# The state's rotation in a complex-decay attention kernel: halves exchanged by ScalarE, rotated by VectorE behind the next keys

## The chip, the cores and the metric

The kernel runs on one core of one Trainium2 chip. The metric is the device time of one execution in microseconds. Three runs of the kernel before are given with their median, and one more execution was taken with a profile.

## What is computed

Three parts follow each other. The change is in the first:

```python
# attention: batch 4, 8 heads, 768 steps, head width 48
scale = np.minimum(mag, 0.999) / (mag + 1e-06)        # mag = |a|
a_re_n, a_im_n = (a_re * scale, a_im * scale)
for t in range(S):
    new_re = ar * S_re - ai * S_im
    new_im = ar * S_im + ai * S_re
    kv = np.einsum('bhd,bhe->bhde', k[:, :, t], v[:, :, t])
    S_re, S_im = (new_re + kv, new_im)
    y[:, :, t] = np.einsum('bhd,bhde->bhe', q[:, :, t], S_re)
# then: x = y as (3072, 384); a mixture of 8 experts (top 1, hidden 1024)
# with a skip score; then relu(x @ w_in)^2 @ w_out with hidden 2048
```

A complex state S of 48x48 a head decays by a complex factor at each step and takes in the outer product of key and value; the output is the query times its real part.

## The kernel before

**Chunks.** The attention is cut into 24 chunks of 128 steps (NT = 24): four sequences (the batches) of six chunks (NC = 6), one after the other, all 8 heads in each chunk as 4 pairs. Chunk i opens a sequence if i is a multiple of 6 and closes it if i leaves 5. A first stage (up to 150 us) makes running products of the normalized decays, tile `A`. Then comes the loop over chunks, in the functions `chunks()` of each engine, whose order of work is written out by hand; the engines meet by semaphores only. The routing, the experts and the last feed-forward part come behind it: each engine passes `stage2_read`, which waits for the last chunk's logits, so nothing of them starts earlier.

**One chunk.** `Pc` are the running products of the chunk (ScalarE gathers them from `A`, L904). ScalarE and VectorE compute the inverse of their squared size: `psq` (ScalarE, L913), `p2` (VectorE, L1263, written p in the profile, which leaves numbers out of names), `root` and `inv` (ScalarE, L917 and L921), `err` and a step on `inv` (VectorE, L1267, L1271), applied to keys and queries in `divided` (L1280, tile `qk`). `keys` (L1287) and `queries` (L1294) multiply them with `Pc` into `Ku` and `Qu`, each 128x1024 and held once only. SP copies `Ku` and `Qu` with four DMAs each into `Kt` and `Qt` (L540, L529), two buffers each, in which the partitions 0 to 63 hold the real and 64 to 127 the imaginary part. `keys` of the next chunk waits until these DMAs have landed (`s_kr`), since they read `Ku`; `queries` the same (`s_qr`).

**TensorE in chunk i**, in this order: `update` (psD <- vs, KT, L1696: keys times values, and, except in an opening chunk, the old state added by an identity product, psD <- St, L1700; not in a closing chunk), `rows` of chunk i-1 (psX, L1741: output times identity and router weights), `turns` of chunk i+1 (psT, L1683: `Kt` transposed), `carried` (psY <- Qt, St, L1709), `output` (psY <- scm, vs, L1720), `scores` of chunk i+1 (psS <- Qt, Kt, L1732).

**The state bank.** psD holds the new state of all heads, 128 partitions by 2x4x48. It must be multiplied by the complex decay over the stretch to the next chunk's middle, `ends`. `rotated` (from L1338) does that on VectorE: `Z1` is psD times the real part (L1344, one operation), `Z2` is the other half's rows of psD times the imaginary part, with a sign (L1347): two operations of 64 partitions, since the halves change places, row 64 to row 0 and back. `state` (L1355) adds the two into `St`. The update of the next chunk waits until `Z1`, `Z2` and `St` are done (s_z1, s_z2, s_st), since it writes psD again.

**VectorE in chunk i**: `masked` (scm, L1334), `rotated`, `keys(i + 2)`, `state`, `error(i + 3)`, `queries(i + 2)`, `invert(i + 3)`, `divided(i + 3)`, `summed(i + 4)`, and after every sixth chunk a reduction of logits (L1360).

**ScalarE in chunk i**: `columns(i - 1)` (xT, L962 and L963: the output from psY), `invert(i + 3)` (root, inv), `rows(i - 1)` (parts L968, xs L971, from psX), `turned(i + 1)` (KT, L956: psT copied), `further(i + 4)` (Pc), `store(i - 1)` (two DMAs), `squared(i + 4)` (psq).

**SP in chunk i**: `load_v(i + 3)` (vs, L515), `stack_k(i + 2)` (L540), `stack_q(i + 2)` (L529), `load(i + 4)` (qk, L510), and in the chunks 1 to 6 two pieces of `A` each for the last six chunks' decays (`spread`, L548).

Of the kernel before, what the change touches and what calls it, by code (L numbers as in the profile page):

```python
# [9 lines left out]
ALU = mybir.AluOpType  # L10
# [13 lines left out]
E = 8  # L24
# [51 lines left out]
def build(nc, decay, wide, qkh, vh, q, k, v, w_skip, w_gate, w1, w2, w_in, w_out, y):  # L76
    ctx = ExitStack()
    with ctx:
# [233 lines left out]
        s_z1 = sem("s_z1")  # L312
        s_z2 = sem("s_z2")
        s_st = sem("s_st")
        s_xs = sem("s_xs")
# [19 lines left out]

        s_rc = sem("s_rc")
        s_rk = sem("s_rk")
# [354 lines left out]
        def _(gp):  # L692
# [40 lines left out]
            def ends_of(x, wide_, first, n):  # L733

                w = wide_ - PAIRS
                last, lead = x[:, 2 * L + 1, :, 0:w], x[:, L, :, PAIRS:wide_]
                m, q = em[:, :, :, 0:w], 3 * (n // 8)
                if n:
                    gp.wait_ge(s_ends, n)
                gp.tensor_tensor(m[:, 0], last, lead, ALU.mult)  # L740
                gp.tensor_tensor(m[:, 1], last, lead[:, ::-1], ALU.mult).then_inc(s_em, 1)
                gp.wait_ge(s_em, q + 1)
                gp.tensor_tensor(eb[:, 0, 0:w], m[:, 0, 0], m[:, 0, 1], ALU.add).then_inc(s_em, 1)
                gp.tensor_tensor(eb[:, 1, 0:w], m[:, 1, 1], m[:, 1, 0], ALU.subtract).then_inc(s_em, 1)
                gp.wait_ge(s_em, q + 3)
                for h in range(2):
                    for s in range(2):
                        for r in range(2):
                            gp.tensor_scalar(ends[half(r), s, h, first:first + w], eb[half(h), s, 0:w],
                                             -1.0 if s > r else 1.0, None, ALU.mult).then_inc(s_ends, 1)  # L750
                            n += 1
                            gp.wait_ge(s_ends, n)
# [16 lines left out]
            io = dict(allow_small_or_imprecise_dtypes=True)  # L769
            gp.iota(desc[:, :, :], pattern=[[-1, E], [0, NT]], base=E, channel_multiplier=0, **io).then_inc(s_rc, 1)  # L770
            gp.memset(carry[:, :, :], 1.0).then_inc(s_rk, 1)
            gp.wait_ge(s_rk, 1)
            gp.memset(carry[:, :, 0:1], 0.0)
            gp.memset(ltri[:, :], 0.0).then_inc(s_rk, 1)
            gp.wait_ge(s_rk, 2)
            gp.affine_select(out=ltri[:, :], in_=ltri[:, :], compare_op=ALU.is_ge, fill=-1.0,
# [62 lines left out]
        def _(act):  # L839
# [101 lines left out]
            def chunks():  # L941
# [8 lines left out]
                def turned(i):  # L950
# [5 lines left out]
                    act.copy(KT[:, :, :], psT[:, :, :]).then_inc(s_kT, 1)  # L956

                def columns(i):
                    act.wait_ge(s_yy, i + 1)
                    if i >= 1:  # L960
                        act.wait_ge(s_xt, i)
                    act.copy(xT[:, :, 0:L], psY[:, :, 0:L][:, :, ::-1])  # L962
                    act.copy(xT[:, :, L:C], psY[:, :, L:C]).then_inc(s_xT, 1)  # L963
# [19 lines left out]
                for i in range(NT):  # L983
                    if i >= 1:
                        columns(i - 1)
                    if i + 3 < NT:
                        invert(i + 3)
                    if i >= 1:
                        rows(i - 1)
# [136 lines left out]
        def _(dve):  # L1126
# [201 lines left out]
            def chunks():  # L1328
# [9 lines left out]
                def rotated(i):  # L1338
                    cols = slice(i * PAIRS, (i + 1) * PAIRS)
                    dve.wait_ge(s_ends, 16 if i >= DT else 8)  # L1340
                    dve.wait_ge(s_ds, updates(i))
                    if i >= 1:
                        dve.wait_ge(s_st, updates(i - 1))
                    dve.tensor_tensor(Z1[:, :], psDv, bc(ends[:, 0, :, cols], 3, D), ALU.mult).then_inc(s_z1, 1)  # L1344
                    for s in range(2):
                        r = half(1 - s)
                        last = dve.tensor_tensor(Z2[half(s)], psDv[r], bc(ends[r, 1, :, cols], 3, D), ALU.mult)  # L1347
                    last.then_inc(s_z2, 1)

# [18 lines left out]
                for i in range(NT):  # L1368
                    masked(i)
                    if not closes(i):  # L1370
                        rotated(i)
                    if i + 2 < NT:
                        keys(i + 2)
                    if not closes(i):
                        state(i)
                    if i + 3 < NT:
                        error(i + 3)
                    if i + 2 < NT:
                        queries(i + 2)
# [96 lines left out]

            dve.wait_ge(s_rc, 1)
            then(dve.scalar_tensor_tensor(out=w[:, :, :], in0=d[:, :, :], scalar=0.0,
# [3 lines left out]
            then(dve.tensor_tensor(by_expert(oh), desc[:, :, :], bc(mark[:, :], 1, E), ALU.is_equal))  # L1482
            dve.wait_ge(s_rk, 2)
            then(dve.tensor_tensor_scan(line(inc), carry[:, :, :].rearrange("p e t -> p (e t)"), line(oh), 0.0,
                                        ALU.mult, ALU.add))
            then(dve.memset(one_e[:, :], 1.0))

            dve.wait_ge(s_rk, 4)
            dve.wait_ge(s_rank, 1)
# [79 lines left out]
            for n in range(AHEAD):  # L1569
                wi_low(n)  # L1570
            dve.wait_ge(s_rk, 5)
            dve.wait_ge(s_ntile, 1)
# [78 lines left out]
        def _(pe):  # L1651
# [23 lines left out]
            def chunks():  # L1675
# [9 lines left out]
                def update(i):  # L1685
# [3 lines left out]
                    if i >= 1:  # L1689
                        pe.wait_ge(s_z1, updates(i - 1))  # L1690
                        pe.wait_ge(s_z2, updates(i - 1))
                        pe.wait_ge(s_st, updates(i - 1))
# [108 lines left out]
            for n in range(1, 7):  # L1801
                pe.wait_ge(s_r, n)
                spin(1)
            pe.wait_ge(s_rk, 3)
            pe.wait_ge(s_r, 7)
# [167 lines left out]
```

## Time and profile before

| | us |
|---|---|
| median of 3 runs | 926.47 |
| lowest, highest | 923.04, 934.54 |
| the profiled execution | 924.21 |
| its span | 921.6 |
| TensorE matmuls busy | 799.1 (87%) |
| VectorE busy | 627.7 (68%) |
| ScalarE busy | 475.9 (52%) |
| GpSimd busy | 109.1 (12%) |

The span runs from the first to the last instruction of the core; the profiled execution's own time is 2.6 us longer. Times in the trace count from the span's start. The loop over chunks starts on VectorE at 157.2 us (the mask of chunk 0), its last mask starts at 346.1. Busy shares are over the whole span; the loop has shares of its own. In rows, the first number is the start, the second how long the instructions take together, `x2` their number, and in brackets stands how long the engine was idle ahead of them and what ended that.

### The profile page before, as it was taken

The numbers are of one execution on the slowest core, as the hardware profiler recorded it, in microseconds if no ns is written. First come the engines' busy times: TensorE is split into PE (matmuls) and PEld (weight loads), VectorE is DVE, ScalarE is ACT, GpSimd is POOL, SyncE is SP. The second block draws the span as 40 slices with busy tenths as digits, with TensorE's granted clock in tenths as the row PEclk, the third lists the DMA queues.
The fourth block names the chain that finished last, engine by engine and source line by source line (L and its number), as shares of the span: only waits on it lengthen the run. The fifth ranks groups of instructions, "written<-read, shape, count | busy, mean of one in ns | idle before, by whom it ended". The sixth has DMA issues, their size and how long they took to land.

```text
span 921.6 us, 14757 instructions
## 1 busy us (share of the span) xinstructions
PE 799.1 (87%) x4835; PEld 694.0 (75%) x4835; DVE 627.7 (68%) x1107; ACT 475.9 (52%) x801; POOL 109.1 (12%) x154
## 2 busy tenths in 40 slices
PE   3555504989899997799999999999999999999997
PEld 2333304978888896799999988888888888888886
DVE  5999997989999886687888666434444444443433
ACT  8988855776777833455656633333333333332322
POOL 4000002001000001355555500000000000000000
PEclk9995655999999998799999999999999999999999
DMA  8811115687777765978687440200300300000000
GB/s 248 268 23 22 17 21 149 199 239 224 248 246 244 241 204 185 346 279 289 207 273 275 110 64 0 59 11 1 69 1 0 69 1 1 35 1 0 35 1 34
DMA packets 112171, 113.76 MB, mean 123 GB/s; under 512 B 66493, under 2 KB 83670, under 8 KB 111734
## 3 DMA queue, kind: packets, MB, share of 16 engines
q1 hardware_dynamic: 99026, 89.84, 33.2%
q10 hardware_dynamic: 9060, 12.60, 3.9%
q0 software_dynamic: 4032, 10.63, 3.5%
q8 instruction: 31, 0.51, 0.2%
q14 instruction: 22, 0.18, 0.1%
HBM read 73.57 MB, written 17.71 MB: 99 GB/s over the span
## 4 chain that ended last, share of the span: by engine, by line
PE 62%; DVE 2%; DMA 1%; issue 0%; SPq 0%; ACT 0%; POOL 0%; DVEq 0%
PE psD L1831 8%; PE psD L1830 8%; PE psD L1829 8%; PE psT L1829 6%; PE psT L1831 6%; PE psT L1830 6%; PE psS L1830 4%; PE psS L1829 4%; PE psS L1831 4%; PE psY L1831 1%; PE psY L1830 1%; PE psY L1829 1%; DMA xg<-rows,tabi 1%; PE psS L1732 1%; PE psY L1709 0%; PE psX L1741 0%
## 5 line engine op out<-in xcount | busy, mean ns | idle before, releaser
L1629 DVE TENSOR_TENSOR r<-rl 128x512 f32<-128x512 f32 x96 | 66.5, 692 | 133.8 <-ACT rl L1112 133.8
L1112 ACT ACTIVATE rl<-psD 128x512 f32<-128x512 f32 x96 | 57.4, 598 | 189.0 <-PE psD L1831 188.3
L1829 PE MATMUL psD<-xlT_hi,wi_hi 128*128 128x512 f32 x288 | 112.3, 390 | 0.0
L1830 PE MATMUL psD<-xlT_lo,wi_hi 128*128 128x512 f32 x288 | 112.2, 390 | 0.0
L1831 PE MATMUL psD<-xlT_hi,wi_lo 128*128 128x512 f32 x288 | 112.2, 390 | 0.0
L1321 DVE TENSOR_TENSOR h_lo<-r,h_hi 128x512 fp32r<-128x512 f32 x96 | 66.5, 693 | 65.8 <-ACT h_hi L1115 65.8
L1115 ACT CAST h_hi<-r 128x512 fp32r<-128x512 f32 x96 | 59.6, 620 | 74.0 <-DVE r L1629 74.0
L1829 PE MATMUL psT<-h_hi,wo_hi 128*128 128x512 f32 x192 | 74.8, 390 | 0.0
L1830 PE MATMUL psT<-h_lo,wo_hi 128*128 128x512 f32 x192 | 74.8, 390 | 0.0
L1831 PE MATMUL psT<-h_hi,wo_lo 128*128 128x512 f32 x192 | 74.8, 390 | 0.0
L1830 PEld LDWEIGHTS psD<-xlT_lo,wi_hi 128*128 128x128 f32 x288 | 54.1, 188 | 11.2
L1831 PEld LDWEIGHTS psD<-xlT_hi,wi_lo 128*128 128x128 f32 x288 | 54.1, 188 | 11.2
L1829 PEld LDWEIGHTS psD<-xlT_hi,wi_hi 128*128 128x128 f32 x288 | 54.1, 188 | 11.1
L1663 PE MATMUL psT<-sq,ident 128*128 128x288 f32 x56 | 29.4, 706 | 33.4 <-ACT sq L844 30.6
L1732 PE MATMUL psS<-Qt,Kt 128*128 128x128 f32 x384 | 51.0, 288 | 2.7 <-issue 2.1
L1732 PEld LDWEIGHTS psS<-Qt,Kt 128*128 128x128 f32 x384 | 46.4, 198 | 7.3 <-issue 7.3
L1663 PEld LDWEIGHTS psT<-sq,ident 128*128 128x128 f32 x56 | 17.6, 330 | 44.1 <-DVE nrm L1154 17.9
L904 ACT COPY Pc<-A 128x1024 f32<-128x1024 f32 (+2 forms) x27 | 48.1, 1793 | 2.8 <-DVE A L1201 2.1
L1663 PE MATMUL psS<-sq,ident 128*128 128x288 f32 x56 | 28.8, 696 | 21.4 <-ACT sq L844 21.4
L1180 DVE TENSOR_TENSOR tv<-A,X 128x576 f32<-128x576 f32 x57 | 45.0, 789 | 2.8 <-ACT X L872 1.4
L1663 PEld LDWEIGHTS psS<-sq,ident 128*128 128x128 f32 x56 | 17.3, 323 | 33.1 <-ACT sq L844 27.1
L1830 PEld LDWEIGHTS psT<-h_lo,wo_hi 128*128 128x128 f32 x192 | 36.1, 188 | 7.5
(245 smaller groups left out, 2017.0 us busy)
## 6 DMA issues: line engine op xcount, KB each, us to landing
w1r<-in_moe_w SPq DMA_DIRECT2D x9, 1536.0 KB, 7.6
qk<-in_qkh SPq DMA_DIRECT2D x24, 512.0 KB, 4.1
w2r<-in_moe_w SPq DMA_DIRECT2D x8, 1536.0 KB
A<-in_decay SPq DMA_DIRECT2D x16, 576.0 KB, 4.9
Kt<-Ku SPq DMA_DIRECT2D x88, 96.0 KB, 3.3
Qt<-Qu SPq DMA_DIRECT2D x88, 96.0 KB, 2.4
vs<-in_vh SPq DMA_DIRECT2D x24, 256.0 KB, 4.6
rows<-xs ACTq DMA_DIRECT2D x24, 192.0 KB, 3.8
```

The source lines that it names most:

```text
L904: last = act.copy(Pc[:, i % 3].rearrange("p s (c h t) -> p s c h t", c=PAIRS, h=2)[:, :, :, :, t0:t1], pview(i, t0, t1))
L1112: nc.scalar.activation(rl[:, :], bank[4 + n % 2], ACT.Relu).then_inc(s_rl, 1)
L1115: act.copy(h2[0][:, n % RING, :], r2[:, n % 2, :]).then_inc(s_h2h, 1)
L1180: dve.tensor_tensor(tv[:, :, :].rearrange("p w h s c -> p w h (s c)"), bc(chain[:, :, bass.ds(t, 1)].rearrange("p h o s c -> p h (o s c)") ...
L1321: dve.tensor_tensor(out, whole, high.bitcast(F32), ALU.subtract).then_inc(done, 1)
L1629: dve.tensor_tensor(r2[:, n % 2, :], rl[:, :], rl[:, :], ALU.mult).then_inc(s_r2, 1)
L1663: last = pe.matmul(sums[u][:, h].rearrange("p (t c) -> p t c", t=TB), ident[:, :], x[:, :, s], start=(s == 0), stop=(s == 1))
L1732: last = pe.matmul(psS[:, h, c, :], Kt[:, u, h, c, :], Qt[:, u, h, c, :], start=True, stop=True)
L1829: pe.matmul(out, left[0], right[0], start=first, stop=False)
L1830: pe.matmul(out, left[0], right[1], start=False, stop=False)
L1831: return pe.matmul(out, left[1], right[0], start=False, stop=last)
```

## The change

ScalarE copies the two halves of psD, exchanged, into `Z2` (`exchanged`, behind root and inv, ahead of parts and xs). VectorE's `rotated` keeps `Z1`, and a new `crossed` multiplies the whole `Z2` in place by the imaginary part: one operation of 128 partitions where two of 64 were. Both stand behind `keys(i + 2)`, and `state` behind `error(i + 3)`. A new semaphore s_sw tells that the copies are done; Z1 waits for it in place of s_ds, and the next update on TensorE waits for it in place of s_z2. GpSimd writes the sign of `ends` to the other half, and a semaphore of the routing part (s_rc) is merged with another (s_rk).

```diff
+                def exchanged(i):
+                    if closes(i):
+                        return
+                    act.wait_ge(s_ds, updates(i))
+                    if i >= 1:
+                        act.wait_ge(s_st, updates(i - 1))
+                    for s in range(2):
+                        last = act.copy(Z2[half(s)], psDv[half(1 - s)])
+                    last.then_inc(s_sw, 1)
...
                     if i + 3 < NT:
                         invert(i + 3)
+                    exchanged(i)
                     if i >= 1:
                         rows(i - 1)
...
                 def rotated(i):
                     cols = slice(i * PAIRS, (i + 1) * PAIRS)
                     dve.wait_ge(s_ends, 16 if i >= DT else 8)
-                    dve.wait_ge(s_ds, updates(i))
+                    dve.wait_ge(s_sw, updates(i))
                     if i >= 1:
                         dve.wait_ge(s_st, updates(i - 1))
                     dve.tensor_tensor(Z1[:, :], psDv, bc(ends[:, 0, :, cols], 3, D), ALU.mult).then_inc(s_z1, 1)
-                    for s in range(2):
-                        r = half(1 - s)
-                        last = dve.tensor_tensor(Z2[half(s)], psDv[r], bc(ends[r, 1, :, cols], 3, D), ALU.mult)
-                    last.then_inc(s_z2, 1)
+
+                def crossed(i):
+                    cols = slice(i * PAIRS, (i + 1) * PAIRS)
+                    dve.wait_ge(s_sw, updates(i))
+                    dve.tensor_tensor(Z2[:, :], Z2[:, :], bc(ends[:, 1, :, cols], 3, D), ALU.mult).then_inc(s_z2, 1)
...
                     masked(i)
-                    if not closes(i):
-                        rotated(i)
                     if i + 2 < NT:
                         keys(i + 2)
                     if not closes(i):
-                        state(i)
+                        rotated(i)
+                        crossed(i)
                     if i + 3 < NT:
                         error(i + 3)
+                    if not closes(i):
+                        state(i)
                     if i + 2 < NT:
                         queries(i + 2)
...
                         pe.wait_ge(s_z1, updates(i - 1))
-                        pe.wait_ge(s_z2, updates(i - 1))
+                        pe.wait_ge(s_sw, updates(i - 1))
                         pe.wait_ge(s_st, updates(i - 1))
...
-                                             -1.0 if s > r else 1.0, None, ALU.mult).then_inc(s_ends, 1)
+                                             -1.0 if s and r else 1.0, None, ALU.mult).then_inc(s_ends, 1)
```

VectorE's queue from the mask of one inner chunk to the mask of the next, before (in brackets the semaphores that an instruction waits for):

```order
L1334 TENSOR_TENSOR scm<-psS,causal 128x1024 [waits s_yy,s_sc]
L1344 TENSOR_TENSOR Z1<-psD,ends 128x384 [waits s_st,s_ds,s_ends]
L1347 TENSOR_TENSOR Z2<-psD,ends 64x384 x2
L1287 TENSOR_TENSOR Ku<-Pc,qk 128x1024 [waits s_kr0,s_kin]
L1355 TENSOR_TENSOR St<-Z1,Z2 128x8x48 [waits s_cr,s_z2,s_z1]
L1267 TENSOR_TENSOR err<-p2,inv 128x512 [waits s_inv0]
L1294 TENSOR_TENSOR Qu<-Pc,qk 128x1024 [waits s_qr0,s_kin]
```

The same place now, where the numbers of lines have grown by 11 or 12:

```order
L1345 TENSOR_TENSOR scm<-psS,causal 128x1024 [waits s_yy,s_sc]
L1298 TENSOR_TENSOR Ku<-Pc,qk 128x1024 [waits s_kr0,s_kin]
L1355 TENSOR_TENSOR Z1<-psD,ends 128x384 [waits s_st,s_sw,s_ends]
L1360 TENSOR_TENSOR Z2<-Z2,ends 128x384 [waits s_sw]
L1278 TENSOR_TENSOR err<-p2,inv 128x512 [waits s_inv0]
L1367 TENSOR_TENSOR St<-Z1,Z2 128x8x48 [waits s_cr,s_z2,s_z1]
L1305 TENSOR_TENSOR Qu<-Pc,qk 128x1024 [waits s_qr0,s_kin]
```

Ku has moved up by three operations, two operations on Z2 have become one, and St and err have changed places.

ScalarE's queue in an inner chunk before:

```order
L962 COPY xT<-psY 128x4x64 [waits s_xt,s_yy]
L963 COPY xT<-psY 128x4x64
L917 ACTIVATE root<-p2 128x512 [waits s_p2]
L921 ACTIVATE inv<-root 128x512 [waits s_kin,s_root]
L968 COPY parts<-psX 128x36 [waits s_xt]
L971 COPY xs<-psX 128x384
L956 COPY KT<-psT 128x1024 [waits s_ds,s_tr]
```

And the same place now:

```order
L972 COPY xT<-psY 128x4x64 [waits s_xt,s_yy]
L973 COPY xT<-psY 128x4x64
L917 ACTIVATE root<-p2 128x512 [waits s_p2]
L921 ACTIVATE inv<-root 128x512 [waits s_kin,s_root]
L965 COPY Z2<-psD 64x384 [waits s_st,s_ds]
L965 COPY Z2<-psD 64x384
L978 COPY parts<-psX 128x36 [waits s_xt]
```

The two copies stand behind inv, with a wait for TensorE's update, and ahead of everything that ScalarE does with psX and psT in the chunk.

## Rows read from the trace of the kernel before

**Rows 1.** Busy time of each engine in the four sequences, TensorE's clock, DMA share:
```profile
157.21:208.40 51.19, 45.71 (x449) 42.87 (x448) 46.86 (x70) 34.96 (x50) 0.00 (x0) 0.95 0.75 224
208.40:257.74 49.34, 45.01 (x463) 42.34 (x462) 47.28 (x71) 36.71 (x53) 4.23 (x12) 1.00 0.79 243
257.74:307.46 49.72, 45.76 (x452) 42.70 (x451) 47.20 (x71) 36.96 (x54) 0.00 (x0) 0.97 0.76 239
307.46:351.00 43.54, 42.01 (x440) 39.70 (x438) 34.55 (x49) 20.67 (x39) 0.00 (x0) 1.00 0.75 240
```

Its columns are the stretch, its length, the busy time (and number of instructions) of PE, PEld, DVE, ACT and POOL, then the granted clock as a share of full speed, the DMA share and GB/s.

**Rows 2.** Groups of VectorE's instructions in the loop, 157 to 352 us:
```profile
L1287 DVE TENSOR_TENSOR Ku<-Pc,qk 128x1024 f32<-128x1024 f32 x22 | 27.0, 1225 | 1.3 <-DMA Kt<-Ku 0.7
...
L1347 DVE TENSOR_TENSOR Z<-psD,ends 64x384 f32<-64x384 f32 x40 | 22.2, 555 | 0.9
```

**Rows 3.** Timeline of VectorE in chunk 15:
```profile
282.83 1.22 DVE L1334 TENSOR_TENSOR scm<-psS,causal 128x1024 f32<-128x1024 f32 x1
283.96 0.55 DVE L1344 TENSOR_TENSOR Z<-psD,ends 128x384 f32<-128x384 f32 x1
284.54 1.12 DVE L1347 TENSOR_TENSOR Z<-psD,ends 64x384 f32<-64x384 f32 x2
285.70 1.23 DVE L1287 TENSOR_TENSOR Ku<-Pc,qk 128x1024 f32<-128x1024 f32 x1
286.84 0.55 DVE L1355 TENSOR_TENSOR St<-Z 128x384 f32<-128x384 f32 x1
287.31 0.69 DVE L1267 TENSOR_TENSOR err<-p,inv 128x512 f32<-128x512 f32 x1
287.91 1.22 DVE L1294 TENSOR_TENSOR Qu<-Pc,qk 128x1024 f32<-128x1024 f32 x1
...
291.05 1.22 DVE L1334 TENSOR_TENSOR scm<-psS,causal 128x1024 f32<-128x1024 f32 x1
```

**Rows 4.** Timeline of TensorE's matmuls, of chunks 13 and 19:
```profile
267.98 1.09 PE L1683 MATMUL psT<-ident,Kt 128*128 128x128 f32 x8 [0.44 <-DMA Kt<-Ku]
...
316.24 1.04 PE L1741 MATMUL psX<-idw,xT 128*128 128x105 f32 x8
...
324.30 1.03 PE L1741 MATMUL psX<-idw,xT 128*128 128x105 f32 x8
```

**Rows 5.** Who waited for whom in the loop: total, times, longest:
```profile
PEld psT L1683 <- DMA Kt<-Ku: 13.9, 13, 2.6
```

**Rows 6.** Timeline of SP's queue (issue of DMAs):
```profile
187.52 2.46 SPq L540 DMA_DIRECT2D Kt<-Ku  x4
...
196.34 2.71 SPq L540 DMA_DIRECT2D Kt<-Ku  x4
...
261.86 3.26 SPq L540 DMA_DIRECT2D Kt<-Ku  x4
...
268.37 0.46 SPq L515 DMA_DIRECT2D vs<-in_vh  x1
270.08 3.62 SPq L540 DMA_DIRECT2D Kt<-Ku  x4
```

**Rows 7.** Groups of ScalarE's instructions in the loop:
```profile
L971 ACT COPY xs<-psX 128x384 f32<-128x384 f32 x23 | 11.1, 484 | 0.0
```

**Rows 8.** Timeline of VectorE and ScalarE in chunk 19:
```profile
315.76 0.68 DVE L1263 TENSOR_TENSOR p<-psq 128x512 f32<-128x512 f32 x1
316.36 1.22 DVE L1334 TENSOR_TENSOR scm<-psS,causal 128x1024 f32<-128x1024 f32 x1
316.48 0.63 ACT L917 ACTIVATE root<-p 128x512 f32<-128x512 f32 x1 [0.94 <-DVE p L1263]
...
317.68 0.17 ACT L968 COPY parts<-psX 128x36 f32<-128x36 f32 x1
...
318.18 1.01 ACT L956 COPY KT<-psT 128x1024 f32<-128x1024 f32 x1
...
321.13 1.06 ACT L913 ACTIVATE psq<-Pc 128x1024 f32<-128x1024 f32 x1
```

More of the change, by code:

```diff
@@ L313, in build @@
         s_z2 = sem("s_z2")
+        s_sw = sem("s_sw")
         s_st = sem("s_st")
@@ L334, in pview @@
             return x[:, :, t0:t1, 0:2, n * PAIRS:(n + 1) * PAIRS].rearrange("p h t s c -> p s c h t")
-        s_rc = sem("s_rc")
         s_rk = sem("s_rk")
@@ L769, in _ @@
             io = dict(allow_small_or_imprecise_dtypes=True)
-            gp.iota(desc[:, :, :], pattern=[[-1, E], [0, NT]], base=E, channel_multiplier=0, **io).then_inc(s_rc, 1)
+            gp.iota(desc[:, :, :], pattern=[[-1, E], [0, NT]], base=E, channel_multiplier=0, **io).then_inc(s_rk, 1)
             gp.memset(carry[:, :, :], 1.0).then_inc(s_rk, 1)
-            gp.wait_ge(s_rk, 1)
+            gp.wait_ge(s_rk, 2)
             gp.memset(carry[:, :, 0:1], 0.0)
             gp.memset(ltri[:, :], 0.0).then_inc(s_rk, 1)
-            gp.wait_ge(s_rk, 2)
+            gp.wait_ge(s_rk, 3)
             gp.affine_select(out=ltri[:, :], in_=ltri[:, :], compare_op=ALU.is_ge, fill=-1.0,
@@ L1475, in _ @@
             then(dve.tensor_tensor(d[:, :, :], lgt, bc(best[:, :], 2, E), ALU.subtract))
-            dve.wait_ge(s_rc, 1)
+            dve.wait_ge(s_rk, 1)
             then(dve.scalar_tensor_tensor(out=w[:, :, :], in0=d[:, :, :], scalar=0.0,
@@ L1482, in _ @@
             then(dve.tensor_tensor(by_expert(oh), desc[:, :, :], bc(mark[:, :], 1, E), ALU.is_equal))
-            dve.wait_ge(s_rk, 2)
+            dve.wait_ge(s_rk, 3)
             then(dve.tensor_tensor_scan(line(inc), carry[:, :, :].rearrange("p e t -> p (e t)"), line(oh), 0.0,
@@ L1486, in _ @@
             then(dve.memset(one_e[:, :], 1.0))
-            dve.wait_ge(s_rk, 4)
+            dve.wait_ge(s_rk, 5)
             dve.wait_ge(s_rank, 1)
@@ L1570, in _ @@
                 wi_low(n)
-            dve.wait_ge(s_rk, 5)
+            dve.wait_ge(s_rk, 6)
             dve.wait_ge(s_ntile, 1)
@@ L1803, in _ @@
                 spin(1)
-            pe.wait_ge(s_rk, 3)
+            pe.wait_ge(s_rk, 4)
             pe.wait_ge(s_r, 7)
```

## The prediction

> **What bounds the kernel now.** I read the busy time of each engine over the four sequences of the attention loop first [rows 1]. Six chunks make a sequence, and the reader is to see two engines close to full, not one: in the second sequence of 49.3 us VectorE is busy for 47.3 and TensorE for 45.0, while ScalarE has 36.7 and the DMA engines a share of 0.79. In the fourth, VectorE has only 34.6 of 43.5 us and TensorE 42.0: there nothing is prepared for later chunks, so TensorE alone sets the pace.
>
> Then one chunk of VectorE in order of time [rows 3]. The mask of chunk 15 starts at 282.83, the next at 291.05: 8.22 us with no wait in them. Starts count here, not durations, since an operation starts some 0.08 us before the one ahead has ended (St at 286.84 with 0.55 us, err at 287.31), but not around the two half-width operations: Z1 starts 0.58 us before them, and 1.16 us after their start comes Ku. The three rotations take 285.70 - 283.96 = 1.74 us.
>
> Then TensorE [rows 4]: from one psX product (316.24) to the next (324.30) with no wait between is 8.06 us, its own floor for an inner chunk. Floor and VectorE's 8.22 are 0.16 us apart. What TensorE idles is mostly the wait for the keys' transfers, 13.9 us in 13 waits, the longest 2.6 [rows 5]. Last the queue that issues the keys [rows 6].
>
> All that comes behind the attention waits for its last chunk, so a microsecond saved in these 194 us is saved in the whole. The sum is made against the profiled execution, 924.2 us (span 921.6 and 2.6 around it), 2.3 below the median of 926.5; I add the difference to that median.
>
> **The change part by part.**
> *VectorE loses one of three rotations, 20 times.* The two half operations take 555 ns each [rows 2], as long as the whole Z1 with 0.55 us [rows 3]: width costs nothing, so one whole-width operation does the work of two. What a rotation takes start to start is between 0.58 (as now) and 0.47 us (as St to err, 287.31 - 286.84) [rows 3]. Z1 and Z2 will take two of these in place of 1.74: 0.94 to 1.16, a gain of 0.58 to 0.80 us a chunk. I take 0.80, since the new row writes and reads whole tiles like St. VectorE's floor is then 8.22 - 0.80 = 7.42.
> The Trainium skill has a rule for it: VectorE: DVE Perf Modes, section "Two Vector instructions with no wait between them", says that an instruction whose input or output starts in another quadrant of partitions than the one before starts only when all earlier ones have finished. The halves do that and the new Z2 does not; by the rule 0.80 holds, without it 0.58.
> The new Z2 reads SBUF in place of PSUM. St, both inputs in SBUF, takes 0.55 us, and so does Z1 with one in PSUM [rows 3]: no gain from that. The same page, section "The TRN2 errata — SBUF-src ops pay a fixed extra latency per instruction", has 58 cycles fixed from SBUF and 120 from PSUM at 0.96 GHz, which would be an estimated 65 ns, 1.3 us over 20; the trace disagrees, and I take none of it.
>
> *ScalarE gets two copies of 64x384 from PSUM, 20 times.* No such row exists. The nearest is xs, 128x384 from PSUM, 484 ns [rows 7]; the next operation there starts 0.37 us after it or more. Bounds: 0.37 each, and 1.01 each, as KT for 128x1024 [rows 8]. I take 0.37 + 0.48 = 0.85 us for the pair. Are they hidden? ScalarE's own ring in one chunk runs from p over root, inv, xs, KT, Pc and psq back to p. By [rows 8] root to parts is 1.20, parts to KT 0.50, KT to psq 2.95, psq itself 1.06, then p 0.68 and 0.04 of releases: 6.43, and root some 0.1 after p has ended: 6.5. With the pair 7.4. That is as long as VectorE's new 7.42 and below TensorE's 8.06. So nothing is added, but all cover is used up.
> Z1 waits for the copies too. Root starts 0.12 us after the mask (316.48 against the mask's 316.36, p having started at 315.76 and lasting 0.68); the pair starts 1.2 us later and ends at 2.2 behind the mask's start. On VectorE the mask and Ku fill 2.27 us (1.13 + 1.14). The wait is there, and just covered, because of the second part.
>
> *Ku is moved ahead of the rotations.* It starts some 1.74 us earlier in its chunk, and with it SP's four Kt transfers. Keys were issued at 261.86 and TensorE waited for them until 267.98 [rows 4, 6]: 6.1 us; where nothing is in the way it may be a microsecond less. Now SP stands between v and Kt for 270.08 - 268.37 - 0.46 = 1.25 us, waiting for Ku [rows 6]; that goes, then its own issues are the limit. In inner chunks this takes away TensorE's waits of about 0.5 us, after a closing chunk most of the two or more. A new wait may stand on VectorE: Ku has one buffer and waits for the landing of the keys before. By the numbers: Kt issued at 2.4 behind a mask lands at 7.5 to 8.5; the next Ku wants to start at period + 1.13 = 8.55 to 9.2. It fits, barely at the short period.
> Qu starts 4.3 us behind the mask in place of 5.1, St 3.8 in place of 4.0 [rows 3], and St's readers on TensorE have over a microsecond. TensorE's wait for psD to be free is for the copies in place of Z2, earlier than before. GpSimd's signs and the merged semaphore cost nothing: same instructions.
>
> **Sum.** A chunk with rotations, now 8.22 without waits, falls to between 7.42 and 8.06, say 7.8, since TensorE needs less in a sequence's first and fifth chunk and so has slack to lend. A sequence is then five of these, a closing one of 6.5 (ScalarE's ring without the pair) and 0.4 for a logits reduction: 45.9, against 49.3 and 49.7 now [rows 1]: 3.4 and 3.8 at best; I take 2.8 and 3.2, as transfers at a share of 0.79 will reach 0.84. The first sequence (51.2) has SP as its bound from its fourth chunk: with the A pieces its keys follow each other by 196.34 - 187.52 = 8.8 us without a wait [rows 6], so only what is won in the first chunks stays: 2.5. The last is TensorE's, 42.0 of 43.5 us busy: 0.8. Together 9.3: 924.2 - 9.3 = 914.9, and on the median's scale 926.5 - 9.3 = 917.2.
> Bounds: if TensorE's 8.06 held each of the 20 chunks and no wait went, 20 x 0.16 = 3.2 us; with every wait of TensorE gone 15.3 (the four stretches are 193.8 us, its busy times in them 178.5 [rows 1]).
>
> **The rivals.**
> *Transfers take the place.* SP's issues and the landings set the pace: without waiting for Ku, SP's keys come 270.08 - 261.86 - 1.25 = 7.0 us apart at least, 8.8 in the first sequence. If Kt lands later when more is in flight, Ku waits for it (single buffer) and most of the gain goes. For: the share of 0.79 and landings that already vary by a microsecond. Against: Ku's wait for them is 0.7 us in the whole loop now [rows 2]. Only the first chunks and the waits behind closing chunks gain: 3.5 us, 923.0.
> *ScalarE becomes the bound, slower.* The ring of 6.5 us plus the pair: above 1.7 us for the pair it is longer than 8.22 and the kernel loses. At the upper bound, 2 x 1.01, it is 8.5: 0.3 us over 20 chunks, 6 us, 932.5. For: nothing shows a copy that changes partitions on ScalarE. Against: VectorE does the same shift at no cost of duration.
> *All of TensorE's idle time goes.* For: the keys are early, and with the idle stretches the dips of the granted clock may go too, a mean of 0.95 and 0.97 in the first and third sequence, parts at 1.2 in place of 2.4 GHz, against 1.00 in the others [rows 1]. Against: VectorE would have to run without a gap. Of the 15.3 us some 1.8 stay at the loop's two ends: 13.5, 913.0.
> *It does not do what it says:* the order of the instructions shows one Z2 for two, behind Ku, and the pair on ScalarE, so this is excluded.
>
> **How the numbers follow.** Forecast 60 in 100 (own range 913 to 921), transfers 25, all idle time 8, ScalarE the bound 7. So 917.2, with a range from 911 to 925, which leaves out the slower case and half of the extreme one, and takes in that the three runs shown differ by 11 us. A measurement tells about 2% from no change, 18.5 us. All of TensorE's idle time in the loop is 15.3 us, so more than 2% faster needs luck outside the change: 2 in 100. Slower by over 2% needs chunks of 8.22 + 18.5 / 20 = 9.15, so copies of over 1.3 us each: 1 in 100. Within 2%: 97.
>
> **What would show it.** Right: masks of inner chunks 7.4 to 8.1 us apart; Z1 and Z2 with starts 0.47 apart; the copies 0.48 us each or a bit less; TensorE's waits for Kt from 13.9 us to under 7; sequences of about 46 us. Wrong in the first step: Z2 held at 0.58. Wrong in the second: Z1 waits for the copies by over 0.2 us in most chunks. Wrong in the third: Ku waits for Kt, SP never idle and TensorE still waiting for keys. Any change behind the attention that exceeds a microsecond or two would not be one of mine.

## The result, and the profile after

The changed kernel has a median of 923.5 us in 20 runs (917.6 to 930.7), the kernel before 928.6 us in 20 runs (923.0 to 939.1). The ratio is 0.9949 with a 95% interval of 0.9928 to 0.9970: 0.5% or 4.7 us faster, clear of the noise, and within 2%. The forecast was a gain of 9.3 us. The time lies in the stated range, the size of the gain is half of the forecast.

The profiled execution took 924.5 us, no less than the one of before (924.2), which was a quick one: a second profile of the kernel before (e9 below) took 936.2. Most of these 12 us lie behind the loop. From the loop's end (the start of VectorE's last reduction of logits) to the end of the span there are 570.6 us in the first profile of the kernel before, 580.6 in the second, 572.0 and 571.1 in the two of the change (e10 is its second). The loop itself ended at 351.0 and 352.8 us before and at 349.7 and 351.6 after, only 1.3 and 1.2 us earlier. What a single profile shows of the loop's length is therefore worth a few microseconds either way; a chunk without long waits repeats, 8.21 to 8.22 us in both profiles before and 7.62 to 7.63 in both after.

One chunk of VectorE in order of time, with ScalarE's copies between, in the kernel after. It answers to [rows 3] and [rows 8]:

```profile
172.58 1.22 DVE L1345 TENSOR_TENSOR scm<-psS,causal 128x1024 f32<-128x1024 f32 x1
172.70 0.63 ACT L917 ACTIVATE root<-p 128x512 f32<-128x512 f32 x1 [0.32 <-DVE p L1274]
173.36 0.63 ACT L921 ACTIVATE inv<-root 128x512 f32<-128x512 f32 x1
173.72 1.21 DVE L1298 TENSOR_TENSOR Ku<-Pc,qk 128x1024 f32<-128x1024 f32 x1
174.01 0.96 ACT L965 COPY Z<-psD 64x384 f32<-64x384 f32 x2
...
175.06 0.56 DVE L1355 TENSOR_TENSOR Z<-psD,ends 128x384 f32<-128x384 f32 x1
...
175.53 0.55 DVE L1360 TENSOR_TENSOR Z<-Z,ends 128x384 f32<-128x384 f32 x1
...
176.00 0.68 DVE L1278 TENSOR_TENSOR err<-p,inv 128x512 f32<-128x512 f32 x1
...
180.21 1.21 DVE L1345 TENSOR_TENSOR scm<-psS,causal 128x1024 f32<-128x1024 f32 x1
```

The chunk takes 180.21 - 172.58 = 7.63 us in place of 8.22. Z1 and Z2 start 0.47 us apart, and err 0.47 after Z2, as forecast. Between Ku and Z1, though, lie 1.34 us (175.06 - 173.72), where an operation of this size holds the next back by 1.14: Z1 waits 0.20 us for the copies. They are not shorter for half the partitions, and they don't overlap: two of 0.48 make 0.96, and they began when inv had ended (173.36 + 0.63), not before. Where root starts ahead of the mask, as in chunk 14, Z1 does not wait, and the chunk takes 7.40 us.

The groups of ScalarE and VectorE in the loop that are new or have changed, in the kernel after; they answer to [rows 2] and [rows 7]:

```profile
L965 ACT COPY Z<-psD 64x384 f32<-64x384 f32 x40 | 18.9, 473 | 11.9 <-PE psD L1713 7.8 <-PE psD L1709 3.5
```
```profile
L1298 DVE TENSOR_TENSOR Ku<-Pc,qk 128x1024 f32<-128x1024 f32 x22 | 26.8, 1220 | 9.2 <-DMA Kt<-Ku 9.0
...
L1355 DVE TENSOR_TENSOR Z<-psD,ends 128x384 f32<-128x384 f32 x20 | 11.1, 554 | 5.1 <-ACT Z L965 3.4 <-issue 0.9
...
L1360 DVE TENSOR_TENSOR Z<-Z,ends 128x384 f32<-128x384 f32 x20 | 11.0, 548 | 0.0
```

The reader is to see the first DVE row: Ku, which waited 0.7 us for the landing of the keys before, now waits 9.0. (The wait of 0.20 of Z1 stands in no group, it is too short; it shows in the starts only. The 3.4 us of its row are three longer waits, the longest 2.3.)

The four sequences after, which answer to [rows 1]:

```profile
157.05:205.65 48.60, 45.42 (x456) 43.20 (x454) 43.44 (x64) 40.12 (x60) 0.00 (x0) 0.96 0.78 231
205.65:258.31 52.66, 46.90 (x451) 43.58 (x449) 43.99 (x65) 42.68 (x65) 4.44 (x12) 0.94 0.79 241
258.31:306.86 48.55, 45.65 (x459) 43.16 (x457) 44.16 (x65) 40.88 (x63) 0.00 (x0) 0.96 0.77 240
306.86:349.60 42.74, 41.79 (x440) 39.65 (x438) 31.37 (x44) 25.13 (x49) 0.00 (x0) 1.00 0.80 260
```

VectorE's work has fallen by 3.0 to 3.4 us in each of the first three, the first and third are shorter by 2.6 and 1.2 us, and the second is longer by 3.3. The second profile of the change has 49.2, 51.0 and 47.6, the second of the kernel before 49.9, 50.8 and 51.2. In no profile of either kernel is the second sequence at the forecast 46.5. A part of its 3.3 us goes with TensorE's clock: the granted clock of that sequence was 1.00 before [rows 1] and is 0.94 here, and TensorE is busy for 1.9 us more (46.90 against 45.01). In the second profiles both kernels have 0.97 there.

From the third sequence on TensorE is at its own floor in the inner chunks of the change:

```profile
267.09 1.03 PE L1754 MATMUL psX<-idw,xT 128*128 128x105 f32 x8
...
275.15 1.03 PE L1754 MATMUL psX<-idw,xT 128*128 128x105 f32 x8
...
283.22 1.03 PE L1754 MATMUL psX<-idw,xT 128*128 128x105 f32 x8
```

These starts are 8.06 and 8.07 us apart, the same products before 8.73 and 8.27. In the first profile of the change TensorE still waits for keys in chunks 5 to 9, and in the closing chunks 11 and 17 (1.87 and 2.49 us), where it needs those of the next opening chunk.

The wait in chunk 17 was no shorter than before. SP's queue around the third sequence's end, and TensorE's transposes of the same keys, in the kernel after:

```profile
291.68 0.53 SPq L510 DMA_DIRECT2D qk<-in_qkh  x1
292.26 0.45 SPq L515 DMA_DIRECT2D vs<-in_vh  x1
292.82 3.96 SPq L540 DMA_DIRECT2D Kt<-Ku  x4
```
```profile
300.23 1.33 PE L1696 MATMUL psT<-ident,Kt 128*128 128x128 f32 x8 [2.49 <-DMA Kt<-Ku]
```

Now the same keys in the kernel before, the same two engines:

```profile
295.68 3.32 SPq L540 DMA_DIRECT2D Kt<-Ku  x4
```
```profile
300.83 1.09 PE L1683 MATMUL psT<-ident,Kt 128*128 128x128 f32 x8 [2.05 <-DMA Kt<-Ku]
```

SP issues them 2.9 us earlier and TensorE has them 0.6 us earlier: 7.4 us after the first issue in place of 5.2. Here most of the head start is spent in the transfers, but this is the slowest landing of this profile. For the keys of the opening chunks 12 and 18 the landing took 5.1 and 5.1 us from the first issue before (5.6 and 6.2 in e9), and 6.5 and 7.4 in the change (6.8 and 7.0 in e10); for those of chunk 6 it stayed at 5.1 to 5.4.

Over the keys of chunks 2 to 21 most of the head start is lost elsewhere. The means are in microseconds, from the starts and landings in the traces, and the mask is that of the chunk in which the keys are made:

| | before | e9 | change | e10 |
|---|---|---|---|---|
| start of the mask to start of Ku | 2.80 | 2.84 | 1.63 | 1.73 |
| end of Ku to SP's first issue | 0.33 | 0.27 | 0.74 | 0.70 |
| first issue to the last landing | 5.48 | 5.29 | 5.80 | 5.79 |
| start of the mask to the last landing | 9.83 | 9.62 | 9.40 | 9.45 |

Ku moved up by 1.74 us, yet the keys land only 0.2 to 0.4 us earlier behind the mask: about 0.5 is Ku's own wait for the landing of the keys before (without it Ku starts 1.14 behind the mask), 0.4 is SP, which still issues other transfers when Ku is done, and 0.3 to 0.5 is a longer landing. SP's queue waits for Ku in the loop (total, times, longest), before and then after:

```profile
SPq L540 <- DVE Ku L1287: 25.2, 16, 3.6
```
```profile
SPq L540 <- DVE Ku L1298: 9.9, 12, 1.9
```

### The profile page after: what moved, and what is told of

Its sections match the earlier page's. It is cut to its first block, busy times and chain, and to the rows that moved or that the text cites. A ratio compares the mean times of both kernels' runs of the same rounds, so it can differ in the third digit from the quotient of the medians.

```text
span 921.7 us, 14796 instructions
## 1 busy us (share of the span) xinstructions
PE 795.7 (86%) x4835; PEld 693.5 (75%) x4835; DVE 616.9 (67%) x1087; ACT 496.0 (54%) x841; POOL 107.7 (12%) x154
## 4 chain that ended last, share of the span: by engine, by line
PE 65%; DMA 3%; DVE 2%; SPq 2%; issue 1%; POOL 1%; ACT 0%; DVEq 0%; POOLq 0%
PE psD L1843 8%; PE psD L1844 8%; PE psD L1842 8%; PE psT L1843 6%; PE psT L1844 6%; PE psT L1842 6%; PE psS L1843 3%; PE psS L1842 3%; PE psS L1844 3%; PE psS L1745 2%; PE psD L1709 1%; PE psY L1842 1%; PE psY L1844 1%; PE psY L1843 1%; SPq L540 1%; DMA Kt<-Ku 1%
## 5 line engine op out<-in xcount | busy, mean ns | idle before, releaser
L1191 DVE TENSOR_TENSOR tv<-A,X 128x576 f32<-128x576 f32 x57 | 42.3, 742 | 2.8 <-ACT X L872 1.4
L1676 PE MATMUL psS<-sq,ident 128*128 128x288 f32 x56 | 24.1, 597 | 21.8 <-ACT sq L844 21.8
L1842 PEld LDWEIGHTS psT<-h_hi,wo_hi 128*128 128x128 f32 x192 | 36.0, 188 | 7.6
```

Source lines behind the costliest of these rows:

```text
L1191: dve.tensor_tensor(tv[:, :, :].rearrange("p w h s c -> p w h (s c)"), bc(chain[:, :, bass.ds(t, 1)].rearrange("p h o s c -> p h (o s c)") ...
L1676: last = pe.matmul(sums[u][:, h].rearrange("p (t c) -> p t c", t=TB), ident[:, :], x[:, :, s], start=(s == 0), stop=(s == 1))
L1842: pe.matmul(out, left[0], right[0], start=first, stop=False)
```

## The experiments

All ratios are to the kernel before, from runs on the same chip, with a 95% interval. The change itself has 0.9949 (0.9928 to 0.9970). "The loop's end" is the start of VectorE's last reduction of logits in the one profile of a run: 351.0 us before, 349.7 after. A chunk without waits is called undisturbed, and "chunks 4 to 8" is the time from the mask of chunk 4 to that of chunk 8.

### The two halves of the change

**e1**, the exchange without the new order:

```diff
                     masked(i)
-                    if i + 2 < NT:
-                        keys(i + 2)
                     if not closes(i):
                         rotated(i)
                         crossed(i)
-                    if i + 3 < NT:
-                        error(i + 3)
+                    if i + 2 < NT:
+                        keys(i + 2)
                     if not closes(i):
                         state(i)
+                    if i + 3 < NT:
+                        error(i + 3)
```

> ScalarE's exchange and the one whole-width Z2 alone: Z1 and Z2 stand right behind the mask again, ahead of the next keys. Theory 1 (the keys' transfers set the pace, they lie behind the loads of qk and vs in the same queue, and land some 8 us after the qk load was issued whatever the moment of their own issue): VectorE's saved 0.8 us a chunk turns into waits here as in the change, 2 to 5 us faster than before, much like the change (4.7). Theory 2 (the single Ku buffer is what holds the change back: moved ahead, Ku runs into the landing of the keys before): with Ku late again its 9.0 us of waits are gone and the time is at least as good as the change's. Theory 3 (ScalarE's copies delay Z1): Z1 now starts right behind the mask at 1.2 us but the copies end at 2.2, so Z1 waits 1 us in nearly every chunk, 20 us in all, and the time is that of before or slower.

Measured: 1.0044 (1.0006 to 1.0081), slower than before. VectorE's groups of e1 in the loop:

```profile
L1298 DVE TENSOR_TENSOR Ku<-Pc,qk 128x1024 f32<-128x1024 f32 x22 | 26.8, 1219 | 0.0
...
L1355 DVE TENSOR_TENSOR Z<-psD,ends 128x384 f32<-128x384 f32 x20 | 11.2, 558 | 24.6 <-issue 18.5 <-ACT Z L965 5.2 <-POOL ends L749 0.8
```

Ku waits for nothing, Z1 for 24.6 us, and an undisturbed chunk takes 8.77 us. Theory 3 has this run: without the keys as cover the copies cost more than the operation that they save.

**e2**, the order without the exchange: in the kernel before, `rotated(i)` is placed behind `keys(i + 2)` and `state(i)` behind `error(i + 3)`, nothing else.

> Only the order of VectorE moved (next keys ahead of the three old rotations, St behind err), nothing on ScalarE. Theory 1: the keys are issued 1.7 us earlier but land only a little earlier; VectorE keeps its 8.22 us a chunk; 0 to 2 us faster than before. Theory 2: Ku waits for the landing of the keys before as in the change (9.0 us there), but at 8.22 us a chunk less, 2 to 5 us. Theory 3: all that the change gives is the order, and this gives as much as the change or more, 4.7 us or more.

Measured: 0.9983 (0.9956 to 1.0010), no difference. Chunks stay at 8.22 us. Theory 1 expected this, the others 2 us or more. Neither half shows a gain by itself; what was gained came with the two together, though the intervals of e2 and of the change (0.9928 to 0.9970) overlap a little.

### The term for the copies

**e5**, the pair of copies made twice:

```diff
...
                     for s in range(2):
                         last = act.copy(Z2[half(s)], psDv[half(1 - s)])
+                    for s in range(2):
+                        last = act.copy(Zx[half(s)], psDv[half(1 - s)])
                     last.then_inc(s_sw, 1)
```

> The change with ScalarE's pair of copies made twice (the second pair into a tile that nobody reads, and Z1 and the update wait for all four). In the change the pair took 0.96 us and Z1 started 0.20 us late behind it. Theory A (the wait for the copies costs only where VectorE has no other wait to hide it): 0.9 to 1.0 us more in the chunks in which VectorE sets the pace, about half of 20, so 8 to 12 us slower than the change, 4 to 8 slower than before. Theory B (the waits of Ku for transfers absorb it): under 4 us slower than the change.

Measured: 0.9998 (0.9970 to 1.0025), 4.5 us slower than the change by the two ratios, between the two theories. Undisturbed chunks take 8.59 us, 0.96 more, the whole pair; Ku's waits for Kt fall from 9.0 to 0.8 us and TensorE's from 9.3 to 2.6. Of the 19 us that 20 chunks of 0.96 would make, only 4.5 came out: at this pace the keys have time to land, and the waits for them that the change has are nearly gone.

**e7**, err ahead of Z1 as cover, St behind Qu:

```diff
                     if i + 2 < NT:
                         keys(i + 2)
+                    if i + 3 < NT:
+                        error(i + 3)
                     if not closes(i):
                         rotated(i)
                         crossed(i)
-                    if i + 3 < NT:
-                        error(i + 3)
-                    if not closes(i):
-                        state(i)
                     if i + 2 < NT:
                         queries(i + 2)
+                    if not closes(i):
+                        state(i)
```

> The change with err placed ahead of Z1 and St behind Qu (mask, Ku, err, Z1, Z2, Qu, St), so that 0.6 us of other work covers the end of the copies. If the 0.20 us that Z1 waits is a loss of its own: chunks of VectorE's pace 7.42 in place of 7.63 us, 2 to 3 us faster than the change. If the landing of the keys takes all that VectorE wins: Ku's waits grow from 9.0 to 11 us or more and the time is within 1 us of the change.

The timeline of VectorE in e7:

```profile
232.68 1.22 DVE L1345 TENSOR_TENSOR scm<-psS,causal 128x1024 f32<-128x1024 f32 x1
233.82 1.21 DVE L1298 TENSOR_TENSOR Ku<-Pc,qk 128x1024 f32<-128x1024 f32 x1
234.95 0.68 DVE L1278 TENSOR_TENSOR err<-p,inv 128x512 f32<-128x512 f32 x1
235.55 0.55 DVE L1355 TENSOR_TENSOR Z<-psD,ends 128x384 f32<-128x384 f32 x1
236.02 0.55 DVE L1360 TENSOR_TENSOR Z<-Z,ends 128x384 f32<-128x384 f32 x1
```

The wait of 0.20 is gone, undisturbed chunks take 7.41 us (the forecast was 7.42), and the time is 0.9951 (0.9919 to 0.9984): nothing gained, with 9.7 us of waits of Ku. The second way of the expectation holds, but for its number of 11 us. Below 7.63 us a chunk a faster VectorE no longer shortens the time.

### The buffer of the keys

**e3**, the change with two buffers for Ku:

```diff
+            Kus = [Ku, alloc(two, "Ku_2", [P, 2, W])]
...
-                if i >= 1:
-                    dve.wait_ge(s_kr[(i - 1) % 2], 64 * ((i - 1) // 2 + 1))
-                dve.tensor_tensor(Ku[:, :, :], ...
+                if i >= 2:
+                    dve.wait_ge(s_kr[i % 2], 64 * (i // 2))
+                dve.tensor_tensor(Kus[i % 2][:, :, :], ...
```

> The change with two buffers for Ku, so that the next keys need not wait for the landing of the ones before. Theory 1: VectorE's 9.0 us of waits of Ku for Kt go, but the transfers land no earlier, TensorE's waits for Kt stay at 8 us or more, and the time is within 2 us of the change. Theory 2: the waits are gone and with them the loss: 4 us faster than the change, 9 faster than before.

Measured: 0.9906 (0.9871 to 0.9941), 0.43% or 4.0 us better than the change by the medians of the ratios, which reads like theory 2; but the intervals overlap, and the later pairs that differ by the buffer alone (e8 and e7 with 0.24%, e12 and e11 with 0.39%) put it at 2 to 4 us. Its waits:

```profile
PEld psT L1697 <- DMA Kt<-Ku: 10.0, 8, 2.9
...
PE psT L1697 <- DMA Kt<-Ku: 8.4, 5, 2.7
DVE Qu L1306 <- DMA Qt<-Qu: 5.8, 5, 3.1
```

Ku's waits of 9.0 us are gone; those of TensorE for Kt are as long as in the change, and 5.8 us stand at Qu, where 0.3 stood. That is theory 1's mark. The single buffer was a part of the loss, and behind it stood the next wait for a transfer.

**e6**, the same buffer in the kernel before, the control.

> The kernel before with two buffers for Ku and nothing else, the control of e3. Ku waited for Kt 0.7 us in all there. If the buffer pays only together with the earlier keys: within 1.5 us of before. If it is a gain of its own, 4 us faster than before, and the difference of e3 to the change says nothing of the change.

Measured: 0.9987 (0.9956 to 1.0018): nothing. The buffer pays only where the keys are early.

**e8**, e3 and e7 together.

> Both: two buffers for Ku, and err ahead of Z1 with St behind Qu. If both terms that were missed add up: 4 us (as e3) and 2 to 3 more, 916 to 919. If TensorE's 8.06 us and its waits for Kt are the floor by now: the same as e3, 920.

Measured: 0.9927 (0.9899 to 0.9954). The terms don't add up; TensorE waits 10.9 us for Kt, Qu 7.7 for Qt, and the division of qk 5.6 for its load.

### What holds the transfers

**e4**, smaller loads of v: from chunk 4 on `load_v` brings `vh[i, :, 0:2 * HALF]`, one pair of four.

> The change with the loads of v cut to one of four pairs from chunk 4 on (64 KB in place of 256; the values of other pairs are left from earlier chunks, so a part of the attention's input is left out). Theory 1: fewer bytes lie ahead of the keys, they land 1 us or more earlier, the waits of VectorE (9.0) and TensorE (9.3) for Kt fall to under half, and it is 3 us or more faster than the change. Theory 2 and 3 and a limit in SP's time for issuing: the waits hardly change, within 1 us of the change.

The other values of v send other tokens to the experts, so the whole time (939.2 us) is not comparable. The loop is: its end stands at 345.8 us, against 349.7 and 351.6 in the two profiles of the change. Ku's waits fell from 9.0 to 5.5, TensorE's from 9.3 to 8.1: in theory 1's direction, less than its half. The loop's gain, 4 to 6 us in one profile, is what theory 1 asked for.

**e9** and **e10**, the kernels before and after once more, one execution with a profile each.

> The kernel before once more, for a second profile: in the first the loop's last logits stood at 351.0 us, but the control e6, which differs only by a buffer that it hardly uses, had 356.2. If the loop varies by some us from execution to execution, the first profile was a short one, and this one lies at 351 to 356. If it does not, 351.0 again, and e6 was slowed by its buffer.

> The change once more, for a second profile: the first ended the loop at 349.7 us, only 1.4 before the kernel before, while the timed runs differ by 4.7. If single executions vary: 346 to 350, with waits of Ku for Kt of 7 to 11 us in both. In both, chunks 4 to 8 should take 35 us or more together, as in the first (35.8, before 34.7), if the pieces of A hold them.

The loop of the kernel before ended at 352.8 us (351.0 in the first profile), that of the change at 351.6 (349.7), a little beyond what was expected. In e10 Ku waited 11.0 us. Chunks 4 to 8 took 34.4 in e9 and 37.5 in e10. In e10 one chunk (19) took 10.8 us, with a wait of Ku of 2.9 for a set of keys that landed 8.4 us after its first issue: a single late landing can cost the loop 2 to 3 us.

**e11**, the pieces of A one a chunk over chunks 1 to 12, and **e12**, the same with two buffers:

```diff
-                    if 1 <= i <= 6:
-                        spread(L // SPREAD - 1, range(2 * i - 2, 2 * i))
+                    if 1 <= i <= 12:
+                        spread(L // SPREAD - 1, range(i - 1, i))
```

> The change with the twelve pieces of A (last decays of the late chunks) issued one a chunk over chunks 1 to 12, in place of two a chunk over 1 to 6. In the change chunks 4 to 8 took 35.8 us, no less than before. If the pieces crowd SP's queue and the transfers there and eat the gain: chunks 4 to 8 fall below 34 us, 2 us or more faster than the change. If the keys' landing behind the qk and vs loads is what holds them: within 1 us of the change.

> The thin pieces with two buffers for Ku. If both losses are of their own and add: 4 us (as e3) and 2 more than the change, 916 to 919. If one covers the other: as e3, a ratio to before of 0.991.

Measured: 0.9965 (0.9931 to 0.9998) and 0.9926 (0.9890 to 0.9961): no gain on the change, and none on e3. Chunks 4 to 8 took 34.0 us, 1.8 less than in the change, just not under 34, but chunks 8 to 18 then took 85.8 in place of 82.8. That the moved pieces are paid there is likely, not shown: in e10, with the pieces where they were, chunks 8 to 18 took 79.2.

**e15**, the keys ahead of v in SP's queue: in `chunks()` of SP, `stack_k(i + 2)` stands ahead of `load_v(i + 3)`.

> The change with SP's order K, v, Q, qk in place of v, K, Q, qk in a chunk. If the keys land late since they lie behind 256 KB of v in the same queue: waits of VectorE and TensorE for Kt (9.0 and 9.3, 11.0 and 11.4 in the second profile) fall by a third, 2 us or more faster than the change. If the bytes in flight as a whole are the bound: within 1 us.

Measured: 0.9992 (0.9959 to 1.0024), not faster than the change but rather 4 us slower, with intervals that overlap. The waits of e15:

```profile
PEld psS L1745 <- issue: 12.8, 23, 2.3
...
DVE qk L1291 <- DMA qk<-in_qkh: 6.4, 7, 2.2
PEld psT L1696 <- DMA Kt<-Ku: 5.9, 7, 1.8
DVE Qu L1305 <- DMA Qt<-Qu: 5.0, 5, 2.7
```

TensorE's waits for Kt fell from 9.3 to 5.9 as the order promised, and Ku's from 9.0 to 3.2. In their place the scores wait 12.8 us where it was 6.8 (the row names no releaser; by the program they need Qt as well as Kt), Qu 5.0 where it was 0.3, and qk 6.4 for 2.4. Who goes ahead in SP's queue makes another late. The slower median is not explained by this: in its profile the loop ended at 347.8 us, before that of the change, and 576.9 us lay behind the loop, where it was 572.0. Why is open.

**e13** and **e14**, one more load of 256 KB a chunk, in the change and in the kernel before:

```diff
...
+                        if i >= 3:
+                            act.wait_ge(s_vx[i % 2], 16 * ((i - 1) // 2))
+                        act.dma_start(vx[:, i % 2], vh[i]).then_inc(s_vx[i % 2], 16)
...
```

> The change with one more load of 256 KB a chunk (the same v again, into a tile that nobody reads), issued by ScalarE behind its stores. If the rate of the transfers bounds the changed loop: 4 us or more slower than the change (256 KB at 240 GB/s are 1.1 us a chunk, 25 us in all, of which the slack takes part). If not: within 1.5 us of the change.

> The kernel before with the same extra load. If the rate of the transfers is the bound only since the change: clearly less loss than e13 has against the change, 0 to 3 us. If it bounded the kernel before as well: the same loss as in e13.

Measured: 1.0130 (1.0083 to 1.0176) and 1.0184 (1.0141 to 1.0226), each 1.8% above its own kernel. But ScalarE has a wait for these loads at the loop's end, where they lie behind 3 MB of w_in: from the last mask to the loop's end it took 12.3 us (e13) and 13.8 (e14), where both kernels have 4.9. So the pair was made again, **e17** and **e18**, with the extra loads in chunks 1 to 18 only.

> The change with the extra 256 KB load in chunks 1 to 18 only. If e13's excess was the wait at the end: 5 to 9 us slower than the change (18 x 256 KB at 240 GB/s are 19.7 us, of which the slack takes more than half). If the loop itself lost all: 14 us or more.

> The kernel before with the same. If transfers were a bound of the kernel before as well: 4 us or more slower than before, within 3 us of what e17 loses. If they are a bound only since the change: under 2 us.

Measured: 1.0014 (0.9987 to 1.0041) for the change, 0.65% or 6 us above it, and 1.0088 (1.0049 to 1.0128) for the kernel before, 8 us. Both lose, the kernel before no less. ScalarE's time for issuing the loads is not the cause, since it passes beneath the copy of Pc, here at its longest (e18):

```profile
273.84 2.02 ACT L906 COPY Pc<-A 128x1024 f32<-128x1024 f32 x1
273.88 1.74 ACTq L1001 DMA_DIRECT2D vx<-in_vh  x1
```

So added transfers cost time in the kernel before already: of an estimated 19.7 us that 18 x 256 KB take at 240 GB/s, 8 came out as time, in a loop whose trace shows a DMA share of 0.75 to 0.79 [rows 1].

**e16**, two buffers for Ku, and the loads of v issued by ScalarE behind its stores, out of SP's queue.

> The change with two Ku buffers and the v loads issued by ScalarE's queue. If SP's queue is a bound of its own (0.5 us of issue a chunk, and the order in it): 2 us faster than e3, 918 or a ratio to before of 0.988. If it is not: as e3, 0.991.

Measured: 917.2 us, 0.9893 (0.9860 to 0.9925), the best of all, and faster than both kernels. Against the change the intervals don't overlap; against e3 (0.9906) they do, so that the second part gains by itself is not shown.

## Why the prediction was wrong

*VectorE's operation.* Right: two rotations of 0.47 us in place of 1.74, and a pace of 7.41 us in e7, 7.42 forecast. The rule of the Trainium skill (VectorE: DVE Perf Modes, "Two Vector instructions with no wait between them") led to the 0.47, and the trace agrees: the halves had 0.58, the whole Z2 has 0.47. It was also right to take nothing for Z2's new source in SBUF: Z2 from SBUF takes 548 ns, Z1 from PSUM 554.

*The copies.* The mechanism was right, the size was off: 0.85 us for the pair were forecast and 0.96 measured, and the pair starts behind the end of inv, 1.43 us after the mask and not 1.32. Z1 so waits 0.20 us where "just covered" was written. Yet e7 shows that this cost nothing: with the wait gone the time is the same.

*The earlier keys.* This step failed. The prediction put Kt's issue at 2.4 us behind a mask and its landing at 7.5 to 8.5, a fixed 5.1 to 6.1 us later, and concluded of Ku's wait for the keys before: "It fits, barely at the short period." In the change the first issue stands 3.6 us behind the mask on the mean, and the landing at 9.4. The time from issue to landing was near the forecast on the mean (5.8 us), but it ranged from 4.3 to 7.4, and Ku with its single buffer waited in 9 chunks. Of the waits around closing chunks "most" was to go. That holds for the first (2.4 to 0.5 us, 2.8 to 1.2 in the second profiles), not for the two that follow: 2.1 to 1.9 and 2.1 to 2.5, and in the second profiles 2.5 to 1.4 and 3.1 to 1.7. TensorE's waits for Kt fell from 13.9 to 9.3 us (15.5 to 11.4 in the second profiles), not under 7, and VectorE got 9.0 us of new ones. With it failed the terms of the sum that rest on it, 2.8 and 3.2 us for the second and third sequence: the second did not gain in either profile (49.3 and 50.8 before, 52.7 and 51.0 after), the third gained 1.2 and 3.6. The first gained 2.6 and 0.7 for a forecast of 2.5. The last gained 0.8 as forecast in the first profiles; in the second it lost 2.7 with the late landing of e10.

*The rivals.* What came is the first of them, transfers in the place of VectorE, with 3.5 us; measured 4.7. What spoke against it, that Ku hardly waited for transfers, was the wrong evidence: Ku stood behind VectorE's own 1.74 us of rotations, which covered the landings; moved ahead of them it waits 2.8 us at the old pace (e2) and 9.0 at the new one. And a share of 0.79 was read as room that would be used up to 0.84: it stayed at 0.77 to 0.80, and e17 and e18 show that added bytes cost time in both kernels. The rival in which all of TensorE's idle time goes did not come: 12.8 us of it are left of 15.3, and the dips of the granted clock stayed (0.96, 0.94, 0.96 and 1.00 in the four sequences). ScalarE as the bound did not come, but e1 and e5 show how near it is: 0.96 us more on the copies undo the change (0.9998).

*What stays open.* Why landings vary (4.2 to 6.8 us before, 4.3 to 8.4 in the two profiles of the change) at the same number of bytes is not settled; the experiments show that fewer bytes, another order, or another queue shift the waits, not what a single late landing waits for. Nor is it shown how much of the loss is SP's queue: only the buffer was taken away by itself, for 2 to 4 us. And the profiles put 1.2 to 1.3 us of the gain into the loop where the timed runs have 4.7; with executions that scatter by 13 to 16 us, two profiles of each can't tell these apart.

## What to carry to other kernels

Before an engine is relieved in a loop that streams data, ask what its time was covering: a transfer that can be issued earlier need not land earlier, since its source may have a single buffer, its queue may still be busy, and its landing may take longer; the saved time then becomes waiting. A cheap test is to add a load that nobody needs; how far the kernel before slows down tells how much of added transfers it can hide, whatever the busy shares say. A copy moved to another engine is free only with enough work between it and its reader; the two halves of this change, each alone worth nothing or a loss, gave 0.5% together, and with a second buffer and the loads in another queue 1.1%.

## What the runs showed of the hardware that was not expected

A ScalarE copy of 64 partitions that moves them by 64 takes 473 ns for 384 elements from PSUM, the whole-width copy without a move 484: half the width and the move together change next to nothing. Two such copies in a row take 0.96 us, so the second gains nothing from the first. A DMA share of 0.77 did not mean that more bytes were free of cost. The first 18 chunks took 150.2 and 151.8 us in the two profiles of the kernel before, 149.8 and 147.8 in those of the change; with the extra loads 155.3 (e18) and 154.6 (e17). The busy times of 157 to 306 us, in the order of [rows 1], before and then in e18:

```profile
157.00:306.00 149.00, 135.23 (x1346) 126.66 (x1346) 140.21 (x205) 108.09 (x155) 4.23 (x12) 0.97 0.77 234
```
```profile
157.00:306.00 149.00, 130.22 (x1299) 122.47 (x1299) 137.38 (x201) 104.41 (x151) 3.76 (x12) 0.98 0.86 255
```

The share rises to 0.86 and the rate to 255 GB/s, so the DMA engines did have more in them; but TensorE and VectorE have done less in the same stretch. The keys landed later: from first issue to last landing 6.4 us on the mean in e18, where it was 5.5, over the same 20 sets.
